# Second products as seven instead of eight, and a feature-major output, in a three-stage token kernel

## What was changed

From the fourth pair of layer 1 on (pair number 3), the second products of a step are made by the same seven-product scheme: the four hidden tiles (two of features, two of token blocks) and w_out of the step (two by two blocks of 128 x 256) are combined into seven operands each. Seven products for each of two halves `j` of 128 output features, three matmuls each, make 14 units of three matmuls, 42 per step, as wide as a token block (512 columns, in the last pair 256). VectorE makes four sums of hidden tiles (`sum_h`), ScalarE rounds seven hidden operands instead of four (`round_h`), GpSimd makes seven rests (`rest_h`). Product 1 is copied by ScalarE into a second bank (`seed_y`), and VectorE makes 12 additions into the output per step instead of eight. The weight operands are made from w_out in each step of pairs 3 and 4 (in pair 4 they are also written to DRAM) and are loaded from there in three transfers per step in pairs 5 to 8, 1792 KB instead of 1024 KB, into one buffer instead of two. A unit is placed behind a slot of the products of the next step, from slot 3 on; what doesn't fit (three units in layer 1) is carried into the step after. In layer 2 the output is feature-major, and is turned around behind the kernel. The core of the diff:

```diff
+FAST_FROM = 3
+
+Y_SEVEN = (1, 2, 5, 6, 3, 7, 4)
+Y_WEIGHT = {1: 0, 2: 1, 5: 2, 3: 3, 7: 4, 6: 5, 4: 6}
+Y_PIECE = {1: 0, 2: 0, 5: 1, 3: 1, 7: 2, 6: 2, 4: 2}
+PIECE_LAST = (2, 3, 4)
+PIECE_SLOTS = ((0, 2), (2, 4), (4, 7))
+
+H_MADE = (0, 2, 6, 1, 3, 4, 5)
+H_RANK = {o: n for n, o in enumerate(H_MADE)}
+H_PRODUCT = {0: 1, 1: 5, 2: 2, 3: 6, 4: 3, 5: 7, 6: 4}
+H_TILE = {0: 0, 1: 2, 3: 6}
+Y_PLACE = {2: 0, 6: 2, 3: 2, 5: 6, 7: 6, 4: 4}
...
-        of_step = 8 if layer == 1 or COLS[pair] == BLOCK else 4
+        of_step = 14 if pair >= FAST_FROM else 8
...
+        if s and fast(s - 1):
+            slots = 7 * kinds
+            at = {slot: [y] for slot, y in enumerate(carried)}
+            carried = []
+            for k, y in enumerate(ys):
+                slot = Y_BEGINS + (k * max(14, slots - Y_BEGINS) + 13) // 14
+                if slot < slots:
+                    at.setdefault(slot, []).append(y)
+                else:
+                    carried.append(y)
+            for kind in range(kinds):
+                n = group_of(s, kind)
+                done = [("product", n, 1), ("product", n - 1, 4)] + [("product", n, i) for i in SEVEN[1:-1]]
+                for slot, e in enumerate(done):
+                    units.append(e)
+                    units += at.get(7 * kind + slot, [])
+            continue
...
+        def h_op(o, a):
+
+            if o in (0, 1, 2, 6):
+                return h[:, (0, 2, 1, None, None, None, 3)[o], a, :]
+            if o == 5:
+                return kv_flat[a]
+            return qT_flat[a][:, (o - 3) * BLOCK:(o - 2) * BLOCK]
+
+        def h_source(o):
+
+            return (hid[:, 0, :], h_sum[0], hid[:, 1, :], h_sum[1], hid[:, 1, :], hid[:, 2, :], hid[:, 3, :])[o]
+
+        def w_source(piece):
+
+            return (wraw[:, :, 0:256], wraw[:, :, 256:512], w_sum)[piece]
...
+        def w_op_free(s, piece):
+
+            if s == FIRST_FAST:
+                return units_done(s - 1 if piece == 2 else s - 2)
+            return y_number(s - 1, 1, PIECE_LAST[piece])
+
+        def h_op_free(s, o):
+
+            return units_done(s - 1) if s == FIRST_FAST else y_number(s - 1, 1, H_PRODUCT[o])
+
+        def hid_free(s, t):
+
+            if not fast(s):
+                return [(h_lo_ready, 4 * s + ORDER[t] + 1)]
+            q = s - FIRST_FAST
+            return {0: [(h_op_lo, 7 * q + H_RANK[0] + 1), (h_sums, 4 * q + 4)],
+                    1: [(h_op_lo, 7 * q + H_RANK[4] + 1)],
+                    2: [(h_op_lo, 7 * q + H_RANK[5] + 1)],
+                    3: [(h_op_lo, 7 * q + H_RANK[6] + 1), (h_sums, 4 * q + 1)]}[t]
...
+        def y_bank(s, j, i):
+
+            if s == LAST_STEP and j:
+                return {1: att_banks[1], 2: att_banks[1], 5: a_bank(NGROUPS - 1), 3: a_bank(NGROUPS - 1)}\
+                    .get(i, rounds[2 * NGROUPS % 3])
+            return {1: y_banks[0], 2: y_banks[0], 5: att_banks[0], 3: att_banks[0]}.get(i, y_banks[1])
...
+            def rest_h(s, o):
+                cols = STEPS[s].cols
+                pool.wait_ge(h_op_hi, 7 * (s - FIRST_FAST) + H_RANK[o] + 1)
+                pool.tensor_tensor(h_op(o, 1)[:, 0:cols], h_source(o)[:, 0:cols],
+                                   h_op(o, 0)[:, 0:cols].bitcast(F32), ALU.subtract).then_inc(h_op_lo, 1)
...
+                    elif closer(n) and i in (2, 3, 7):
+                        rest_h(s, H_TILE[TILE[i]])
+                    if GROUPS[n].kind == 1 and i == 5 and fast(s) and GROUPS[n].layer == 1:
+                        add_weights(s)
...
-                if e[0] == "item" and ITEMS[e[1]][e[2]][0] == "KV":
+                if e[0] == "product" and e[2] == 4 and closer(e[1]) and fast(GROUPS[e[1]].step):
+                    for o in H_MADE[3:]:
+                        rest_h(GROUPS[e[1]].step, o)
...
+            def load_w_ops(s, piece):
+
+                a, b = PIECE_SLOTS[piece]
+                sp.wait_ge(w_op_kept, 16 * (F2 // 2))
+                sp.wait_ge(y_done, w_op_free(s, piece))
+                sp.dma_start(w_ops[:, a:b, :, :].bitcast(F32), kept_o2[STEPS[s].number, :, a:b, :, :])\
+                  .then_inc(w_op_in[piece], 16)
...
+                to = x2_dram if STEPS[s].layer == 1 else out
+                sp.dma_start(to[:, m, at:at + cols], y_sb[:, unit, 0:cols]).then_inc(y_stored[unit], 16)
...
+            def round_h(s, o):
+                cols, q, rank = STEPS[s].cols, s - FIRST_FAST, H_RANK[o]
+                if rank < 3:
+                    act.wait_ge(h_ready, 4 * s + rank + 1)
+                else:
+                    act.wait_ge(h_sums, 4 * q + rank - 2)
+                act.wait_ge(y_done, h_op_free(s, o))
+                if q == 0 and o in (3, 4, 5):
+                    act.wait_ge(item_done, NITEMS * BATCH)
+                act.activation(h_op(o, 0)[:, 0:cols], h_source(o)[:, 0:cols], ACT.Copy).then_inc(h_op_hi, 1)
+
+            def round_weights(s, piece):
+                q = s - FIRST_FAST
+                a, b = PIECE_SLOTS[piece]
+                act.wait_ge(y_done, w_op_free(s, piece))
+                if STEPS[s].layer == 2 and STEPS[s].number:
+                    act.wait_ge(w_op_kept, 16 * STEPS[s].number)
+                act.wait_ge(wraw_in, 16 * (q + 1))
+                if piece:
+                    act.wait_ge(w_sums, 4 * q + 2 * piece)
+                act.activation(w_ops[:, a:b, 0, :], w_source(piece), ACT.Copy).then_inc(w_op_hi, 1)
+
+            def seed_y(s, j):
+
+                cols = STEPS[s].cols
+                act.wait_ge(y_done, y_number(s, j, 1))
+                if s == LAST_STEP and j:
+                    act.wait_ge(*taken(NGROUPS - 2, 2))
+                elif j:
+                    act.wait_ge(y_taken, y_take(s, 0, 4))
+                else:
+                    act.wait_ge(y_taken, y_take(s - 1, 1, 4) if s > FIRST_FAST else STEPS[s].takes)
+                act.activation(y_bank(s, j, 6)[:, 0:cols], y_bank(s, j, 1)[:, 0:cols], ACT.Copy)\
+                   .then_inc(y_seeded, 1)
...
+                elif e[0] == "y" and fast(e[1]) and y_units(e[1])[e[2]][1] == 1:
+                    seed_y(e[1], y_units(e[1])[e[2]][0])
...
+                elif e[0] == "product" and e[2] == 4 and closer(e[1]) and fast(GROUPS[e[1]].step):
+                    round_h(GROUPS[e[1]].step, 1)
...
+                if e[0] == "product" and e[2] == 4 and closer(e[1]) and fast(GROUPS[e[1]].step):
+                    for o in (3, 4, 5):
+                        round_h(GROUPS[e[1]].step, o)
...
+            def sum_h(s, o):
+
+                cols, q = STEPS[s].cols, s - FIRST_FAST
+                tile = [hid[:, t, 0:cols] for t in range(4)]
+                s1, s2 = h_sum[0][:, 0:cols], h_sum[1][:, 0:cols]
+                if o == 1:
+                    dve.wait_ge(h_ready, 4 * s + 4)
+                    if q:
+                        dve.wait_ge(h_op_lo, 7 * q)
+                    else:
+                        dve.wait_ge(k_max_ready, PAIRS * BATCH)
+                        dve.wait_ge(item_done, NITEMS * BATCH)
+                    dve.tensor_tensor(s1, tile[2], tile[3], ALU.add).then_inc(h_sums, 1)
+                elif o == 3:
+                    dve.wait_ge(h_sums, 4 * q + 1)
+                    dve.tensor_tensor(s2, s1, tile[0], ALU.subtract).then_inc(h_sums, 1)
+                elif o == 4:
+                    dve.wait_ge(h_sums, 4 * q + 2)
+                    dve.wait_ge(h_op_lo, 7 * q + H_RANK[2] + 1)
+                    dve.tensor_tensor(tile[1], tile[1], s2, ALU.subtract).then_inc(h_sums, 1)
+                else:
+                    dve.tensor_tensor(tile[2], tile[0], tile[2], ALU.subtract).then_inc(h_sums, 1)
...
+            def add_y(s, j, i):
+
+                step, cols = STEPS[s], STEPS[s].cols
+                unit = Y_PLACE[i] + j
+                src, to = y_bank(s, j, i)[:, 0:cols], y_sb[:, unit, 0:cols]
+                dve.wait_ge(y_done, y_number(s, j, i))
+                if step.number == 0 and i in (2, 5, 6, 4):
+                    dve.wait_ge(y_stored[unit], 16 * (step.pair + (1 if unit < 4 else 0)))
+                    dve.tensor_copy(to, src).then_inc(y_taken, 1)
+                    return
+                if i in (3, 7):
+                    dve.wait_ge(y_taken, y_take(s, j, 6 if i == 3 else 5))
+                else:
+                    dve.wait_ge(y_taken, y_take(s - 1, j, {2: 2, 4: 4, 5: 7, 6: 3}[i]))
+                dve.tensor_tensor(to, to, src, ALU.add).then_inc(y_taken, 1)
...
+                    if i == 4 and closer(n) and fast(GROUPS[n].step):
+                        sum_h(GROUPS[n].step, 1)
+                        sum_h(GROUPS[n].step, 3)
...
+                    if i == 4 and closer(n) and fast(GROUPS[n].step):
+                        sum_h(GROUPS[n].step, 4)
+                        sum_h(GROUPS[n].step, 5)
...
+            def second_seventh(s, j, i):
+                q, cols = s - FIRST_FAST, STEPS[s].cols
+                dst = y_bank(s, j, i)[:, 0:cols]
...
```

(93 more changed lines are left out.)

199 lines of the change are left out of this document (127 added, 72 removed).

## The computation

```python
q_s = exp(q - max(q, -1)); q_s /= sum(q_s, -1) + 1e-9
k_s = exp(k - max(k, 2));  k_s /= sum(k_s, 2) + 1e-9
x = q_s @ (k_s.T @ v)                               # per head; tokens x 512
g = x @ w_gate                                      # 512 x 1536
x = (g / (1 + exp(-g)) * (x @ w_val)) @ w_out       # layer 1, 1536 x 512
h = max(max(x @ w1, x @ w2), x @ w3)                # layer 2, 512 x 768 each
out = h @ moe2_w_out                                # 768 x 512
```

## The kernel as it stood

| | |
|---|---|
| time, median of 3 runs | 1502.35 us (1501.95 to 1503.04) |
| the profiled execution, its time / its span | 1500.6 us / 1498.4 us |
| granted TensorE clock, mean | 0.998 |
| TensorE busy (matmuls) | 1464.3 us, 98%, 7002 matmuls |
| VectorE, ScalarE, GpSimd busy | 807.6, 539.8, 654.2 us |
| moved by DMA | 335.68 MB, mean 224 GB/s |
| chain that ended last, by engine | PE 86%, DVE 5%, ACT 3%, issue 3%, DMA 2%, POOL 2% |

### Profiler output for the unedited kernel

How to read it: one execution, slowest core, us unless ns; L and a number is a source line. 1 busy time by engine, 2 the same in 40 slices (tenths; PEclk the granted TensorE clock), 3 DMA queues, 4 the chain that set the end, 5 groups by cost and what they waited for, 6 DMA issues and landing times.

```text
span 1498.4 us, 20608 instructions
## 1 busy us (share of the span) xinstructions
PE 1464.3 (98%) x7002; PEld 1222.7 (82%) x7002; DVE 807.6 (54%) x1308; ACT 539.8 (36%) x964; POOL 654.2 (44%) x519
## 2 busy tenths in 40 slices
PE   7798999999999999999999999999999999999999
PEld 7677778888788888888888888888888888888898
DVE  5556576856867547664464444534533633533444
ACT  4545354534434324332242223444322322322222
POOL 5677655748524234331331242888722313312211
PEclk9999999999999999999999999999999999999999
DMA  8998586765867766746655563486775585475595
GB/s 271 335 348 284 179 301 218 275 239 199 305 210 238 237 204 194 226 131 194 220 180 177 180 207 126 158 327 245 261 254 174 159 280 178 134 246 177 169 329 190
DMA packets 150630, 335.68 MB, mean 224 GB/s; under 512 B 12800, under 2 KB 30208, under 8 KB 142848
## 3 DMA queue, kind: packets, MB, share of 16 engines
q1 hardware_dynamic: 144432, 323.08, 64.3%
q10 hardware_dynamic: 6096, 11.28, 2.3%
HBM read 259.08 MB, written 75.24 MB: 223 GB/s over the span
## 4 chain that ended last, share of the span: by engine, by line
PE 86%; DVE 5%; ACT 3%; issue 3%; DMA 2%; POOL 2%; ACTq 0%; DVEq 0%; POOLq 0%
PE round L1649 13%; PE round L1652 13%; PE round L1651 13%; PE y_bank L1677 8%; PE y_bank L1679 8%; PE y_bank L1678 8%; PE third_bank L1649 5%; PE third_bank L1652 5%; PE third_bank L1651 5%; PE att_bank L1582 2%; ACT xops L1188 1%; PE round L1539 1%; PE round L1540 1%; PE round L1541 1%; DMA q_sb<-q 1%
## 5 line engine op out<-in xcount | busy, mean ns | idle before, releaser
L656 POOL TENSOR_TENSOR h<-hid,h 128x512 fp32r<-128x512 f32 (+1 forms) x156 | 200.7, 1288 | 517.0 <-ACT h L1145 516.9
L1649 PE MATMUL round<-xops,wring 128*128 128x512 f32 (+1 forms) x930 | 356.5, 383 | 3.2 <-DVE c L1377 2.8
L1652 PE MATMUL round<-xops,wring 128*128 128x512 f32 (+1 forms) x930 | 352.9, 379 | 0.0
L1651 PE MATMUL round<-xops,wring 128*128 128x512 f32 (+1 forms) x930 | 352.6, 379 | 0.0
L1442 DVE TENSOR_TENSOR y_sb<-y_sb,y_bank 128x512 f32<-128x512 f32 x232 | 158.5, 684 | 227.6 <-PE y_bank L1679 227.1
L1649 PEld LDWEIGHTS round<-xops,wring 128*128 128x128 f32 x930 | 174.9, 188 | 37.5 <-DVE c L1377 3.2
L1652 PEld LDWEIGHTS round<-xops,wring 128*128 128x128 f32 x930 | 174.9, 188 | 33.4
L1651 PEld LDWEIGHTS round<-xops,wring 128*128 128x128 f32 x930 | 175.0, 188 | 31.7
L1145 ACT ACTIVATE h<-hid 128x512 fp32r<-128x512 f32 (+1 forms) x156 | 95.4, 612 | 203.2 <-DVE hid L1403 125.0
L1677 PE MATMUL y_bank<-h,wout 128*128 128x512 f32 x384 | 151.8, 395 | 0.0
L1679 PE MATMUL y_bank<-h,wout 128*128 128x512 f32 x384 | 149.8, 390 | 0.0
(11 more groups left out here) (198 smaller groups left out, 2549.3 us busy)
## 6 DMA issues: line engine op xcount, KB each, us to landing
wring<-kept SPq DMA_DIRECT2D x216, 512.0 KB, 4.0
wout<-kept_o SPq DMA_DIRECT2D x36, 1024.0 KB, 6.2
wring<-kept SPq DMA_DIRECT2D x108, 256.0 KB, 3.3
stage<-x_dram SPq DMA_DIRECT2D x32, 512.0 KB, 5.9
kept<-wring SPq DMA_DIRECT2D x9, 1792.0 KB, 9.5
kept<-wring SPq DMA_DIRECT2D x12, 1024.0 KB, 6.3
raw<-w_g SPq DMA_DIRECT2D x21, 512.0 KB, 5.6
x_dram<-y_sb SPq DMA_DIRECT2D x36, 256.0 KB, 4.2
```

What stands on the lines that cost most here:

```text
L656: pool.tensor_tensor(h[:, t, 1, 0:cols], hid[:, t, 0:cols], h[:, t, 0, 0:cols].bitcast(F32), ALU.subtract).then_inc(h_lo_ready, 1)
L1649: pe.matmul(dst[:, 0:g.cols], hi, x1, start=(i in (1, 5) and c == 0), stop=False, skip_group_check=True)
L1651: pe.matmul(dst[:, 0:g.cols], hi, x2, start=False, stop=False, skip_group_check=True)
L1652: mm = pe.matmul(dst[:, 0:g.cols], lo, x1, start=False, stop=(c == 1), skip_group_check=True)
```

## Expected

TensorE was taken to bound the kernel wherever the change acts. Removed matmuls worth at most 25.8 us, less 20 us added through the other engines' order, left 6 us gained: 1496 us, range 1482 to 1512.

## On the chip

The edit cost 6.9% of the run time.

The changed kernel took 1606.46 us (median of 4 runs, 1603.55 to 1607.97) beside 1502.69 us before (4 runs, 1501.95 to 1503.6): ratio 1.0687, 95% interval 1.0674 to 1.07. The forecast was 1496 us, range 1482 to 1512.

What follows compares the result with a forecast made beforehand.

Steps and rivals of the forecast that it cites:

- The removed matmuls: Second products from the fourth pair on: 24.5 us in 18 full steps, 1.3 us in three narrow ones, at most 25.8 us.
- ScalarE's copy that product 2 starts from: Fourth pair: it stands behind the last hidden tile's rounding, which waits for carried products; 1.4 us at five steps, 7 us.
- the seed of the outputs: Fourth pair: it stands behind four more roundings, a tanh and a weight piece; about 1 us more per step, 5 us.
- ScalarE's late copy for product 7 in layer 2: Layer 2: the same roundings stand ahead of this copy; 0.5 us allowed in each of 12 steps, 6 us.
- the sum of what is added: Costs added, 20 us: 7 and 5 us in the fourth pair, 6 us in layer 2, 2 us at the end.
- 2 us for the very end: Allowance of 2 us for the chain at the very end of the kernel.
- one weight piece on ScalarE: Fourth pair: one of the items ahead of the outputs' seed, within the about 1 us more per step, 5 us.
- The way to the other side: Layer 2: product 7's copy 1.4 us late every step, twice that in narrow ones; 1510 us; slower overall given 0.26.
- the first terms: Whole kernel: at most 25.8 us of matmuls removed, less 20 us added on other engines, 6 us gained.

## Afterwards

### Why the prediction was wrong

**The main cause.** TensorE, which before had one wait of 0.4 us in these stages, waits 82.9 us, most of it because the new operand work on ScalarE, VectorE and GpSimd stands in front of the seeds, copies and additions that hand the banks on, and each of these engines works in order. With every matmul, seed, addition and transfer kept and only the new operand work reduced (8 columns, on VectorE fills that read nothing), the kernel took 1522.5 us instead of 1606.5, and TensorE's waits fell to 29.2 us: about 84 of the 104 us are this.

**What was right.** The removed matmuls were put at 25.8 us, 0.227 us for each of 108 and a little in the narrow pair (1.3 us; its own factors give 1.2). The interval between matmuls nearly held in undisturbed stretches, 0.230 us on average. It was forecast that in the fourth pair (pair 3) ScalarE's copy that product 2 starts from stands behind a rounding that waits for a carried second product, and that the seed of the outputs stands behind four more roundings. The trace has both, 1.26 and 1.07 us of waiting per regular step, and with the roundings and rests put later in ScalarE's and GpSimd's order, and nothing left out, the pair fell from 206.9 to 189.1 us. ScalarE's late copy for product 7 in layer 2, allowed for with 0.5 us, cost TensorE a wait of 0.74 us per regular step.

**The step that failed is the sum of what is added: 20 us, where about 131 us came.** (In the profiled executions the stages lie over the time before less the removed matmuls by 35.3 us in pair 3, 48.4 in pair 4, 36.8 in pairs 5 to 7 and 11.1 from pair 8 to the end.) The sum was made of regular steps, with 2 us for the very end, and it put no time on VectorE. Four things were missing:

- *Pair 4 makes its weight operands on VectorE.* The forecast counted one weight piece on ScalarE, and nothing on VectorE. Seven more operations per step stand in front of the additions that free TensorE's banks; the pair lost 44 us against before. With fills of 8 columns in their place, which read nothing, it took 140.5 us instead of 163.6, and the kernel about 22 us less.
- *A VectorE sum of two SBUF operands waits for the GpSimd instruction that is running.* The weight sums of 256 columns took 1.37 to 2.48 us in a step where GpSimd was at work. On only 8 columns two of them still took 1.21 and 2.31 us beside GpSimd instructions of 1.30 and 2.38 us, and 0.17 us where GpSimd was idle; a fill took 0.07 us beside GpSimd. The hidden sums of 512 columns took 0.69 us where GpSimd was idle, and up to 2.2 us beside it. The forecast gave none of these sums a time. The Trainium skill has this in "GPSIMD Engine Reference", section "1. Specifications", which says that GpSimd's SBUF interfaces are shared with VectorE and contend with VectorE instructions that have two SBUF inputs; the trace agrees, 2.31 us for 8 columns beside a GpSimd instruction of 2.38 us.
- *Pair ends.* There the rests of the next pair's x operands, old work that TensorE had not waited for, come between the hidden sums: 3.24 us for one of them, a wait of TensorE of 4.21 us behind the sums. Pair 6 took 126.8 us instead of 118.5, and 5.3 of these 8.3 us lie in its last step (46.5 us instead of 41.2). The largest pair end is that of pair 3, whose last step took 42.7 us instead of 31.6, and 36.7 us with the operand work reduced.
- *The clock.* TensorE's granted clock had been at its full level in all these stages. After most of the longer waits the records show it at the lower level, half the rate, with starts 0.43 us apart instead of 0.227. A count over the timeline gives 118 such matmuls, about 0.2 us each: 24 us that no wait shows. The Trainium skill has in "TensorE: Matmul & The Clock Gate", section "What's actually happening", that the throttled state is the default and activity releases it; the records agree: 0.74 as the mean of the 10 us with the wait of 5.19 us, 1.00 later in unbroken work. The mean clock was 0.976 in this kernel and 0.997 with the operand work reduced.

With these the sum nearly closes. There are 83 us of waits and 24 us at the lower clock. Restarts make about 14 us, 53 waits at 0.27 us: behind a wait of 1.07 us the interval between two matmuls was 1.46 us, with 0.11 us more at the next. About 7 us come because wide matmuls without a wait between them start 0.230 us after the last one on average, within the new units 0.232, instead of 0.227. Less the 25.8 us removed this is 102 us, and in the two traces the stages from pair 3 on are 106 us apart.

**The way to the other side** that the forecast named was the copy for product 7, 1.4 us late in every step of layer 2 and twice that in the narrow ones, for 1510 us (its own terms make that 1516). That was the wrong place: this wait made 9.5 us in all. The direction could have been suspected from the first terms, which left 6 us of a gain of 25.8, while every term left out could only take from it.

**What stays open.** With the operand work nearly gone the kernel was still 1.43% slower than before (1.21 to 1.66%), 46 us over the ideal of 1476.9, the time before less the removed matmuls. So the 20 us of the forecast were too few even without the operand work. TensorE's waits there are 15.3 us for the copy that product 2 starts from, behind the rounding of the last hidden tile, which stayed whole (1.26 us per regular step of pair 3, about 2 us at the ends of pairs), 7.8 us for additions and 4.7 us for weight transfers in the last pair. A count over that trace gives 29 us of waits, 6 of restarts, 2 at the lower clock and 7 for later starts, which is about what its stages lie over the ideal (43.5 us). These shares were read from the trace only, and not taken apart by a run. Nor was it tried why the matmuls start 1 to 2% later.

### What to carry to other kernels

Removing matmuls from a kernel whose TensorE is busy 98% of the time pays only as far as the other engines deliver in time: put a time on each added operation, and follow each engine in its own order through the irregular stretches too (where weights are made, where one block ends), since there the old work and the new meet. For a VectorE sum of two SBUF operands that starts beside a GpSimd instruction, count the rest of that instruction and not only the columns (here 2.31 us for 8 columns); when an experiment shrinks such an operation, check in the trace that it became shorter. A wait of TensorE is worth more than its length: here about 14 us of restarts and 24 us at half clock came on top of 83 us of waits.

### What was not expected of the hardware

- VectorE sums of two SBUF operands, 8 columns wide, took 1.21 and 2.31 us beside GpSimd instructions of 1.30 and 2.38 us and ended 0.02 to 0.03 us after them; with GpSimd idle such a sum took 0.17 us, and beside GpSimd 0.07 us was enough for a fill of the same 8 columns.
- The granted clock fell to the lower level behind waits of TensorE of 2.1 to 5.5 us (0.66 to 0.74 as the mean of 10 us where it fell furthest), but not behind every one of these: it stayed at 1.00 behind a single wait of 2.56 us in pair 4, and through the waits of 1.26 and 1.07 us of the regular steps in the fourth pair.
